# First k and q turned and copied ahead of the branch, and an earlier load of DVE's branch register, in an attention and two-layer expert kernel

### Which function is being tuned?

```python
# attention: q, k, v are (4, 8, 768, 64)
scores = scale * q @ k.T - slopes[h] * dist
scores = where(is_global | is_local, scores, -1e9)
x = softmax(scores) @ v                       # to (3072, 512)
# each expert layer (gates differ a little between the two)
e_idx = argmax(x @ w_gate, axis=1)            # 8 experts
for e in range(8):
    h = maximum(x[mask] @ w1[e], 0)           # 512 -> 1024
    out[mask] = gate * (h @ w2[e])            # 1024 -> 512
```

### What does the change do?

TensorE's first k and q transposes, and ACT's copies of them, stood inside the windowed side of the branch; they now stand between the load of the branch register and the branch. DVE loads its branch register directly behind the instruction that writes the flag, ahead of the mask and bias set-up, instead of right before its branch. The general side gets waits for the first transposes and copies, and does not run with these inputs.

```diff
@@ general_loads (general side, not run here)
+                if j == 0:
+                    sp.wait_ge(k_ps, 1 + FIRST)
+                    sp.wait_ge(q_ps, 1 + FIRST)
@@ general_act (general side, not run here)
+            act.wait_ge(k_done, since(1))
+            act.wait_ge(q_done, since(1))
@@ ACT
             act.wait_ge(s_flag, 1)
             fast = act.value_load(fast_i[0:1, 0:1], min_val=0, max_val=1)
+            copy_k(0, 0)
+            copy_q(0, 0)
             with act.If(fast > 0):
-                copy_k(0, 0)
-                copy_q(0, 0)
@@ DVE
             V.tensor_copy(fast_i[:, :], n_f[:, 6:7]).then_inc(s_flag, 1)
+            dve.wait_ge(s_flag, 1)
+            fast = dve.value_load(fast_i[0:1, 0:1], min_val=0, max_val=1)
...
-            dve.wait_ge(s_flag, 1)
-            fast = dve.value_load(fast_i[0:1, 0:1], min_val=0, max_val=1)
             with dve.If(fast > 0):
                 attention_steps(dve, step, early_work)
@@ TensorE
             pe.wait_ge(s_flag, 1)
             fast = pe.value_load(fast_i[0:1, 0:1], min_val=0, max_val=1)
+            k_transposes(0, 0)
+            q_transposes(0, 0)
             with pe.If(fast < 1):
                 general_pe(pe)
                 pe.wait_ge(g_lgd, NT + FIRST)
                 early_product(range(PIECES))
             with pe.Else():
-                k_transposes(0, 0)
-                q_transposes(0, 0)
                 attention_steps(pe, step, after_step)
```

### Where does the old version spend its time?

How to read it: one execution, slowest core, us unless ns; L and a number is a source line. 1 busy time by engine, 2 the same in 40 slices (tenths; PEclk the granted TensorE clock), 3 DMA queues, 4 the chain that set the end, 5 groups by cost and what they waited for, 6 DMA issues and landing times.

```text
span 1036.9 us, 25278 instructions
## 1 busy us (share of the span) xinstructions
PE 984.6 (95%) x6666; PEld 690.8 (67%) x6666; DVE 663.8 (64%) x2715; ACT 341.7 (33%) x1087; POOL 193.5 (19%) x406
## 2 busy tenths in 40 slices
PE   3999999998999999999999998999999999999993
PEld 2888888876756757674767675666757665676771
DVE  5788888866796877687767668545453445444332
ACT  3877777743132232222222222112221213112111
POOL 1122222321121122122121232201111101111011
PEclk9999999999999999999999999999999999999997
DMA  9976657764125515151515150365525245211100
GB/s 176 223 171 153 153 143 223 277 247 128 40 59 177 197 43 188 42 186 42 188 43 191 43 196 27 70 208 194 197 49 189 71 160 171 68 32 42 36 20 13
DMA packets 148576, 131.65 MB, mean 127 GB/s; under 512 B 96204, under 2 KB 121100, under 8 KB 146320
## 3 DMA queue, kind: packets, MB, share of 16 engines
q1 hardware_dynamic: 123136, 51.42, 21.6%
q10 hardware_dynamic: 17376, 57.75, 15.4%
q0 software_dynamic: 7984, 21.56, 6.0%
HBM read 102.52 MB, written 26.92 MB: 125 GB/s over the span
## 4 chain that ended last, share of the span: by engine, by line
PE 53%; issue 24%; DMA 11%; POOL 5%; DVE 4%; POOLq 1%; ACT 1%; SPq 1%; DVEq 0%; ACTq 0%
PE bank L1620 14%; PE bank L1630 13%; DMA bins<-q_in,sidx 10%; PE bank L1514 8%; PE bank L1566 5%; PE bank L1605 4%; PE bank L1742 4%; PE bank L1718 3%; POOL q_in L872 3%; POOL pad_p L815 2%; PE bank L1532 1%; DMA kv<-in_k_dram 1%; PE bank L1726 0%; POOL x_g L651 0%; DMA pay<-bins 0%
## 5 line engine op out<-in xcount | busy, mean ns | idle before, releaser
L1620 PEld LDWEIGHTS bank<-x_gt,w_sb 128*128 128x128 f32 x1856 | 211.8, 193 | 10.7 <-issue 8.1
L1620 PE MATMUL bank<-x_gt,w_sb 128*128 128x128 f32 x1856 | 215.8, 277 | 2.5 <-ACT x_gt L981 2.5
L1630 PE MATMUL bank<-w_sb,h_t 128*128 128x512 f32 x464 | 204.1, 593 | 1.5 <-ACT h_t L1043 1.5
L815 POOL TENSOR_TENSOR pad_p<-zeros 128x1 f32<-128x1 f32 x159 | 37.0, 233 | 767.2 <-DVE y_two L1415 229.9
L1630 PEld LDWEIGHTS bank<-w_sb,h_t 128*128 128x128 f32 x464 | 85.9, 190 | 98.8 <-issue 98.8
L1043 ACT ACTIVATE h_t<-bank 128x256 f32<-128x256 f32 x168 | 61.7, 383 | 248.0 <-PE bank L1620 233.7
L1279 DVE STREAM_TRANSPOSE x_st<-x_g 128x512 f32<-128x512 f32 x66 | 73.0, 1107 | 57.8 <-DMA pay<-bins 47.3
L1620 PEld LDWEIGHTS bank<-x_gt,kv 128*128 128x128 f32 x832 | 95.8, 195 | 6.9 <-issue 3.5
L1620 PE MATMUL bank<-x_gt,kv 128*128 128x128 f32 x832 | 97.5, 279 | 2.4 <-ACT x_gt L981 2.4
L1630 PE MATMUL bank<-kv,h_t 128*128 128x512 f32 x208 | 91.7, 593 | 0.0
L1080 ACT ACTIVATE y_two<-y_two 128x512 f32<-128x512 f32 x32 | 20.2, 631 | 192.9 <-DVE y_two L1415 153.0
(11 more groups left out here) (207 smaller groups left out, 1360.1 us busy)
## 6 DMA issues: line engine op xcount, KB each, us to landing
w_sb<-in_moe_w_dram ACTq DMA_DIRECT2D x18, 2048.0 KB, 9.1
kv<-in_moe_w_dram ACTq DMA_DIRECT2D x8, 2048.0 KB, 8.5
x_g<-bins SPq DMA_DIRECT2D x388, 32.0 KB
w_sb<-in_moe_w_dram SPq DMA_DIRECT2D x4, 2048.0 KB, 12.9
q_in<-in_q_dram SPq DMA_DIRECT2D x24, 256.0 KB, 3.8
kv<-in_k_dram SPq DMA_DIRECT2D x24, 256.0 KB, 4.4
kv<-in_v_dram SPq DMA_DIRECT2D x24, 256.0 KB, 3.5
kv<-in_moe_w_dram SPq DMA_DIRECT2D x2, 2048.0 KB, 13.0
```

Source lines behind the costliest of these rows:

```text
L815: return nc.gpsimd.tensor_tensor(pad_p[:, at:at + 1], zeros[:, 0:1], zeros[:, 0:1], ALU.add)
L1620: m_ = T.matmul(banks[k][:, f * P:(f + 1) * P], w1[:, c * FF + at:c * FF + at + P], x_gt[:, c, :], start=(c == 0), stop=(c == KC - 1))
L1630: m_ = T.matmul(banks[4][:, :], h_t[:, c, :], w2[:, c * DM:(c + 1) * DM], start=(c == 0), stop=(c == FC - 1))
```

### How fast was the old version?

| what | value |
| --- | --- |
| time, median of 3 runs | 1038.77 us (1037.3 to 1039.06) |
| the profiled execution's own time | 1038.48 us |
| its span in the profile | 1036.9 us |
| TensorE matmuls busy (PE) | 984.6 us, 95% |
| TensorE weight loads busy (PEld) | 690.8 us, 67% |
| DVE busy | 663.8 us, 64% |
| ACT busy | 341.7 us, 33% |
| GpSimd busy (POOL) | 193.5 us, 19% |
| first transpose starts | 14.26 us |

### What was expected?

TensorE's way into the branch was taken to bound the start, with DVE the next limit, capping the gain near 1.5 us. Sum: 1038.77 less 0.8 to 1.5, about 1037.6 us, range 1035.6 to 1039.2.

### Did it help?

The edit hardly moved the run time (-0.25%).

The changed kernel takes 1035.63 us (median of 12 runs, 1034.19 to 1036.59) against 1038.34 us for the kernel before in the same comparison (12 runs, 1036.48 to 1039.51). The ratio is 0.9975, 95% interval 0.9966 to 0.9984: faster by 2.7 us, 0.25%.

A forecast was written before the change was run, and what follows sets the result against it.

The forecast's parts named there:

- Register load and branch: TensorE's start: loading the branch register and entering the branch fill 7.03 to 14.26, 7.23 us; the change removes none.
- lower case of the sum: TensorE's entry: sequencer reaches the branch only after the transposes, in it at 16.2 us; scores start 0.83 us sooner.
- cap the gain near 1.5 us: DVE before its first scores: its set-up, register load and branch are the next limit, holding the gain near 1.5 us.
- fuller overlap: TensorE's entry: the entry also runs under the transposes, so scores start up to 0.83 + 1.95 = 2.8 us sooner.
- DVE's stall on its load: DVE's set-up: bias table pushed behind the scores, branch entered some 2 us later, giving 1040.8; slower by over 0.2%: 0.10.
- An earlier start: Attention from 24.6 to 40 us: TensorE busy 15.32 of 15.40 us, so starting 1 us or so earlier should reach the end.
- over 0.2% faster: Whole kernel: time falls by over 0.2%, chance 0.30; within 0.2% had 0.60.

The follow-up runs named there:

- the kernel with three changes on top: Changed kernel with DVE's small set-up moved back, second to sixth tiles' loads held, DVE's register load put behind eight bias instructions: 1028.84 us, ratio 0.9918.
- 14 fillers: Changed kernel with 14 transposes of the identity added behind the first q transposes, ahead of TensorE's branch: 1037.40 us, ratio 0.9999.

### Why the change gained 2.7 us: the transposes ran under TensorE's code fetch

The main cause: TensorE's way from the flag into its branch ends near 14.3 us whether or not the first transposes stand in front of it. The packet of its code fetch is on the DMA queue between 11.2 and 11.5 us in both kernels. Before, TensorE started its first transpose at 14.26 us. After, it starts its first scores at 14.39, with the transposes done from 8.49 to 10.46 us and the copies behind them. That takes the 1.95 us of transposes and the 0.83 us of waiting for the copies off the path, less the 0.13 us by which the entry ends later: 17.04 - 14.39 = 2.65 us. The measured gain is 2.7 us (ratio 0.9975, interval 0.9966 to 0.9984); in a second comparison the ratio is 0.9972 (0.9961 to 0.9982), so the agreement of 2.65 and 2.7 is closer than the noise allows one to read.

Point by point against what was predicted (1037.6 us, a gain of about 1.2, with 2.8 as the most that the start could give):

- Register load and branch were said to fill the 7.23 us from flag to first transpose, with none of it removed by the change: right. It is the branch more than the load. With the sides of TensorE's branch swapped in the program, so that no far jump is made at the entry, the trace has no such packet from 7 to 20 us, and the first transpose came at 8.73 us, held by k alone. The same load cost DVE 0.96 us. With the loads of later tiles held back, TensorE's instruction fetch came about 2 us sooner and the first transpose at 12.10 instead of 14.26 us, in one execution, so part of the entry is most likely the wait of this fetch behind data on the DMA engines.
- The lower case of the sum, 0.8 us, was that TensorE's sequencer reaches the branch only when the transposes are done, at 16.2 us. It is not what happens. Eight transposes in front of the branch moved the end of the entry by 0.13 us. It isn't free without bound: with 14 more transposes there the fetch came 1.2 us later or so (12.4 to 12.8 us), the scores started 1.23 us later, at 15.62, and the kernel took 1037.40 us, ratio 0.9999 to the one before.
- DVE was expected to cap the gain near 1.5 us: this is the term that was mis-sized. The 4.51 us of idle time before DVE's first scores were taken as a stretch into which its own load and branch fit, and the cap was a guess within it. They were a wait for TensorE's scores: with the transposes and copies moved and DVE's load left where it was, load and branch fitted into 1.37 us and DVE took the scores at 16.51 us, as early as with the whole change. By themselves load and branch take 1.14 us: with the sides of TensorE's branch swapped the scores were done at 13.91 us, and DVE, its set-up over at 14.96, began at 16.10. From the set-up's end at 14.65 in the kernel before, that would have let DVE begin near 15.8 us (an estimate), over 3 us before its 19.16. So the fuller overlap of 2.65 us passed whole.
- For a slower time DVE's stall on its load was to push it some 2 us behind: it did not. The stall is 0.96 us, its set-up ends 1.19 us later, and it still takes the scores 0.04 us after they end. The moved load alone left the start unmoved (scores at 17.09 against 17.04 us) and gave a ratio of 0.9990 (0.9981 to 0.9999), a tenth of a per cent whose cause stays open.
- An earlier start was to pass on to the end, as TensorE is busy 15.32 of 15.40 us from 24.6 us on: right. The first scores are 2.65 us sooner, the last matmuls of attention 218.4 - 215.5 = 2.9 us, and 2.5 in a second trace of the changed kernel, where TensorE's long durations lasted one step longer. Behind that the profiled executions differ by more (their spans by 5.0 us); the median times say 2.7.

ACT's part of the change doesn't matter: with its copies behind its branch again the kernel took 1034.47 us, ratio 0.9963 (0.9949 to 0.9976), and the first copy started 0.25 us later.

The forecast was 1037.6 us with a gain of about 1.2, and the range of 1035.6 to 1039.2 held the measured 1035.63 by 0.03 us, which is luck; the side that came true, over 0.2% faster, had been given a chance of 0.30. The overlap was named as possible and priced rightly at 2.8 us, and the guess for DVE took about half of it off again, with no row for it. The row that spoke against it was there: where an engine's idle time before an instruction ends 0.04 us after another engine's work that it needs, that work is most likely what it waited for, even if the row says "issue".

### What carries over to other kernels?

When an engine stands still before a branch whose other side is long, put work that both sides can have between the register load and the branch: here eight transposes ran under the code fetch, and 14 more delayed it by 1.2 us. Don't turn the sides around to save the entry without looking at the exit, because the long side must be jumped over somewhere: swapped, this kernel lost 9.7 us of idle TensorE at the exit and took 1042.8 us. And compare "issue" idle times right behind every branch when code is moved: here a second stop of 4.5 us went away when 12 small instructions were moved.

### What did the runs show of the hardware?

- The cost of leaving a branch over a long side: 5.38 us on DVE and, four instructions further, 4.50 us again; 9.5 to 9.7 us on TensorE when the sides of its branch are swapped in the program. With DVE's small set-up moved behind its third step the second stop is gone, and the kernel takes 1030.38 us, ratio 0.9933 to the one before against 0.9975 for the change: some 4 us, more than the whole change. That the stop is the end of a block of code is argued, not shown.
- From the packet of the queue that is taken as TensorE's code fetch to the first matmul behind the jump some 3 us pass: packet from 11.2 to 11.5 us and work at 14.26 in the kernel before, from 8.8 to 9.2 and 12.10 with later loads held, from 12.4 to 12.8 and 15.62 with 14 more transposes ahead of the branch (2.6 us or so in the kernel with three changes on top, 10.2 to 10.5 and 12.93).
- A register load and a branch that falls through cost DVE 1.14 us together, the load right behind the flag 0.96 us of idle time.
- TensorE's first matmuls run at half pace while the profile's granted clock reads 1.00. The eight matmul records of the first scores take 2.08 us at 14.39 and those of the third step 1.14 at 21.77 in the changed kernel. The column has two levels later in the same traces (0.50 from 232 to 242 us, behind 9.68 us in which TensorE stood idle, with the sides of its branch swapped), so at the start of a trace it is the durations that should be believed. The Trainium skill, page "TensorE: Matmul & The Clock Gate", section "What's actually happening", gives 1.2 GHz as the default of an idle engine and 2.4 GHz for a busy one; the durations agree, the column doesn't.
- In these traces the durations went with what TensorE did just before, and not with how early it began. With 14 fillers behind the first transposes it had gone over to short ones by 12.0 us, and the scores after 2.82 us of idle time took 2.08 us; where only 0.46 us were idle between the same fillers and the scores, they took 1.14 us. With 16 transposes before the flag, at long durations throughout, the first scores at 14.18 us took 2.08 us.
